# A routed expert kernel: five weight pieces held back instead of three, and one eighth of a layer moved in TensorE's order

## The diff under test

Three things are changed. Five pieces of the second expert are held back where three were, and the gathers are dealt out over five pieces; the threshold of a load rises by 9/4 tiles a piece where it rose by 11/6. Of tile 0's layer 2, the products of chunk 6 (three matmuls) go behind the transposes of tile 1's x, ahead of its layer 1. The two register loads of tile 2 move up behind layer 1 of tile 1, tile 2 is written out, and the loop begins at tile 3.

```diff
--- before.py
+++ after.py
@@ -739,9 +739,10 @@
                     mm = split3(ps_y[:], hT, c, wslice(a), wslice(a + EW), c == 0, c == HC - 1)
                 return mm
 
-            def layer1(t):
-                before = pe.value_load(tile_before[0:1, bass.ds(t, 1)], min_val=0, max_val=E - 1)
-                slot = pe.value_load(tile_slot[0:1, bass.ds(t, 1)], min_val=0, max_val=1)
+            def layer1(t, before=None, slot=None):
+                if before is None:
+                    before = pe.value_load(tile_before[0:1, bass.ds(t, 1)], min_val=0, max_val=E - 1)
+                    slot = pe.value_load(tile_slot[0:1, bass.ds(t, 1)], min_val=0, max_val=1)
                 pe.wait_ge(w_lo, (EW // CH) * before + F * D // (P * CH))
                 pe.wait_ge(m_xlo, t + 1)
                 for j in range(2):
@@ -775,6 +776,9 @@
 
             def expert_step(t, last=False):
                 layer1(t)
+                expert_rest(t, last)
+
+            def expert_rest(t, last=False):
                 slot = pe.value_load(tile_slot[0:1, bass.ds(t - 1, 1)], min_val=0, max_val=1)
                 layer2(t - 1, 0, slot)
                 turn_h(t, 0)
@@ -791,13 +795,18 @@
             turn_h(0, 1, first=True)
             layer2_first(0, 6)
             turn_x(1)
+            layer2_first(6, 7)
             pe.wait_ge(r_tables, 1)
             layer1_second()
+            second_before = pe.value_load(tile_before[0:1, 2:3], min_val=0, max_val=E - 1)
+            second_slot = pe.value_load(tile_slot[0:1, 2:3], min_val=0, max_val=1)
             turn_h(1, 0)
             turn_x(2)
-            layer2_first(6, HC).then_inc(m_y, 1)
+            layer2_first(7, HC).then_inc(m_y, 1)
             turn_h(1, 1)
-            with pe.Fori(2, MT - 1) as t:
+            layer1(2, second_before, second_slot)
+            expert_rest(2)
+            with pe.Fori(3, MT - 1) as t:
                 expert_step(t)
             expert_step(MT - 1, last=True)
             slot = pe.value_load(tile_slot[0:1, MT - 1:MT], min_val=0, max_val=1)
@@ -1411,15 +1420,15 @@
         @block.gpsimd
         def _(pool):
             PER = EW // CH
-            HELD = 3
-            HELD_GATHERS = [4, 6, 12, AHEAD]
+            HELD = 5
+            HELD_GATHERS = [4, 5, 6, 9, 15, AHEAD]
 
             def load(n, m, u, src):
 
                 if not (isinstance(n, int) and n < 2):
                     pool.wait_ge(w_lo, n - 1)
                 if isinstance(n, int) and n < 2 * PER - HELD:
-                    pool.wait_ge(scores, 2 * min(max(4, 11 * n // 6 - 1), TILES))
+                    pool.wait_ge(scores, 2 * min(max(4, 9 * n // 4 - 1), TILES))
                 pool.dma_start(stage[u][:], src).then_inc(w_in[u], 16)
 
             def convert(n, m, u, hi, lo):
```

## The computation

```python
def reference(q, k, v, w_gate, w_noise, noise, w1, w2, g_gate, g_val, g_out):
    # attention, 4 batches x 8 heads x 576 x 64, window 32; half of the heads with dilation 4
    p = softmax(where(mask, q @ k.T / 8, -1e9))
    x = (p @ v).transpose(0, 2, 1, 3).reshape(2304, 512)
    # 8 experts, two of them for each token
    nl = x @ w_gate + log1p(exp(x @ w_noise)) * noise
    top2, weight = argtop2(nl), softmax(top2_values(nl))
    out = zeros_like(x)
    for e in range(8):                       # w1[e] 512 x 1024, w2[e] 1024 x 512
        out[rows of e] += weight * (relu(x[rows of e] @ w1[e]) @ w2[e])
    # gated feed-forward, 512 -> 1536 -> 512
    return (silu(out @ g_gate) * (out @ g_val)) @ g_out      # all in float32
```

## Where the time went without the edit

| what | value |
|---|---|
| time, median of 3 runs | 1116.07 us (1115.63 to 1116.91) |
| profiled execution, its own time | 1111.89 us |
| span in the profile | 1109.9 us |
| TensorE matmuls busy | 1097.9 us, 99% of the span |
| TensorE clock granted | 9 tenths or more in all 40 slices |
| GpSimd busy | 477.4 us, 43% |
| loads of expert weights | 64 of 512 KB, 4.1 us from issue to landing |
| multiplications on GpSimd (L1428) | 82, mean 1904 ns |
| subtractions on GpSimd (L1430) | 82, mean 2404 ns |

### Its profile

The page is one execution under the profiler, slowest core; times in us unless marked ns, Lnnn a source line. Parts: engine busy times, 40 slices in busy tenths (PEclk is TensorE's granted clock), DMA queues, the critical chain, the costliest instruction groups (busy, mean ns, idle before and its releaser), DMA issues.

```text
span 1109.9 us, 19323 instructions
## 1 busy us (share of the span) xinstructions
PE 1097.9 (99%) x6351; PEld 959.1 (86%) x6352; DVE 402.0 (36%) x1064; ACT 284.1 (26%) x626; POOL 477.4 (43%) x331
## 2 busy tenths in 40 slices
PE   9999899999999999999999999999999999999998
PEld 7888778888888888888888889999999999999998
DVE  6778722222222222222222243433322423324322
ACT  7887112211111221221121132221211211211212
POOL 3863364888858493939776258120100200200000
PEclk9999999999999999999999999999999999999999
DMA  8996288876524242434434224020110200200000
GB/s 282 309 304 206 77 286 285 260 247 192 153 92 146 72 143 77 146 89 138 132 112 134 86 61 129 1 86 1 39 47 0 85 0 0 85 0 0 29 1 29
DMA packets 59589, 126.50 MB, mean 114 GB/s; under 512 B 7616, under 2 KB 19584, under 8 KB 59552
## 3 DMA queue, kind: packets, MB, share of 16 engines
q0 software_dynamic: 18128, 63.71, 19.3%
q1 hardware_dynamic: 29472, 40.60, 10.8%
q10 hardware_dynamic: 11952, 21.70, 5.9%
HBM read 92.95 MB, written 33.03 MB: 114 GB/s over the span
## 4 chain that ended last, share of the span: by engine, by line
PE 95%; DVE 2%; DMA 1%; ACT 0%; issue 0%; SPq 0%; DVEq 0%
PE bank L676 15%; PE bank L677 14%; PE bank L678 14%; PE wide L833 5%; PE wide L834 5%; PE wide L832 5%; PE bank L833 4%; PE bank L834 4%; PE bank L832 4%; PE wide L867 3%; PE wide L869 3%; PE wide L868 3%; PE wide L618 2%; PE wide L772 2%; PE bank L563 2%; PE bank L869 2%
## 5 line engine op out<-in xcount | busy, mean ns | idle before, releaser
L1428 POOL TENSOR_TENSOR wts<-stage,cfs 128x1024 fp32r<-128x1024 f32 x82 | 156.1, 1904 | 107.3 <-PE bank L678 95.1
L1430 POOL TENSOR_TENSOR wts<-stage,wts 128x1024 fp32r<-128x1024 f32 x82 | 197.1, 2404 | 6.4
L1131 DVE TENSOR_TENSOR hid<-wide,hid 128x512 fp32r<-128x512 f32 x86 | 59.4, 691 | 253.7 <-ACT hid L1324 253.7
L676 PE MATMUL bank<-wts,hid 128*128 (+1 forms) x344 | 138.2, 402 | 0.0
L1528 POOL DMA_INDIRECT rest<-ysort,posi x36 | 34.3, 953 | 241.0 <-PE bank L815 231.3
L1324 ACT CAST hid<-wide 128x512 fp32r<-128x512 f32 x86 | 50.5, 587 | 332.6 <-PE wide L772 308.0
L677 PE MATMUL bank<-wts,hid 128*128 (+1 forms) x344 | 135.4, 394 | 0.0
L678 PE MATMUL bank<-wts,hid 128*128 (+1 forms) x344 | 134.9, 392 | 0.0
L676 PE MATMUL bank<-wts,xin 128*128 x328 | 131.6, 401 | 1.0 <-issue 1.0
L677 PE MATMUL bank<-wts,xin 128*128 x328 | 129.3, 394 | 0.0
L678 PE MATMUL bank<-wts,xin 128*128 x328 | 127.7, 389 | 0.0
(11 more groups left out here) (177 smaller groups left out, 1866.2 us busy)
## 6 DMA issues: line engine op xcount, KB each, us to landing
stage<-wexp POOLq DMA_DIRECT2D x64, 512.0 KB, 4.1
ysort<-rest ACTq DMA_DIRECT2D x42, 256.0 KB, 2.1
xsort<-rest SPq DMA_DIRECT2D x40, 256.0 KB, 2.6
rest<-xsort ACTq DMA_DIRECT2D x40, 256.0 KB, 2.8
stage<-wffn POOLq DMA_DIRECT2D x18, 512.0 KB, 3.9
arena<-vt SPq DMA_DIRECT2D x24, 260.0 KB, 4.8
arena<-kt SPq DMA_DIRECT2D x24, 256.0 KB, 3.7
out<-rest SPq DMA_DIRECT2D x18, 256.0 KB, 3.8
```

The source lines that it names most:

```text
L676: pe.matmul(dst, lhs[:, 0, c, :], w_hi_at, start=first, stop=False)
L1131: nc.vector.tensor_tensor(hT[:, 1, cs, :], wide[0][:, half, :].rearrange("p (c i) -> p c i", c=4), hT[:, 0, cs, :].bitcast(F32), ALU.subtr ...
L1428: nc.gpsimd.tensor_tensor(hi, stage[u][:], cvec(K_ONE, 1).to_broadcast([P, CH]), ALU.mult).then_inc(w_hi, 1)
L1430: nc.gpsimd.tensor_tensor(lo, stage[u][:], hi.bitcast(F32), ALU.subtract).then_inc(w_lo, 1)
```

## Timing with the edit

Slower: a run takes 0.67% more time than it did.

The changed kernel takes 1122.11 us (median of 7 runs, 1118.95 to 1128.84) against 1116.07 us (7 runs, 1113.30 to 1118.49). The ratio is 1.0067, 95% interval 1.0044 to 1.0089: slower by 7.5 us (4.9 to 9.9; the two medians alone are 6.0 us apart). The profiled execution took 1122.11 us, its span is 1119.9 us.

The account below looks back on a forecast made before the run. The prediction took TensorE to bound the kernel where the change acts: 1116.07 us, less 1.0 us of TensorE gain, plus 0.6 us of overdrawn slack for the third expert's pieces, gave 1115.7 us, range 1113.9 to 1117.6.

Parts of the forecast that it names:

- this path: On GpSimd, two more conversions of 4.3 us come ahead of the third expert's pieces, whose first user is tile 10's layer 2.
- its slack: From the pieces' last conversion (256.74) to tile 10's layer 2 (near 261.2): 4.4 us, less TensorE's 1.0 us gain, so 3.4 us.
- TensorE's own gain: On TensorE, attention through tile 3's loop entry: 0.1 + 0.7 + 0.4 - 0.2 = 1.0 us less.
- the pieces would begin 4 us late: On GpSimd, the third expert's pieces begin 4 us after 197.33, the gathers' fixed waits on free buffers hiding part.
- The forecast had 0.6 us: At tile 10's layer 2: the late pieces likely overdraw the 3.4 us slack by 0.6 us, added to the time.
- its case for the slower side: Third expert's pieces 7 us late or more, stalling tile 10 about 3.6 us: 1118.7 us; slower by over 0.2% had chance 0.14.
- 0.7 us at the wait for tile 1's x: Layer 1 of tile 1 waits 1.00 us for x's high part; chunk 6's three matmuls fill 0.7 us of it.
- 0.4 us ahead of tile 2's layer 1: With registers loaded earlier, tile 2's layer 1 begins some 0.1 us after its x, saving another 0.4 us.
- 0.2 us given back at the loop's new entry: The loop's new entry at tile 3 may cost 0.2 us of TensorE's gain.
- the 0.1 us expected: In attention, spreading loads and making two pieces less wins about 0.1 us of TensorE's gaps in each stretch, counted as 0.1 us.

## Looking back

### Why the prediction was wrong

The change was forecast at 1115.7 us, no change, with a range up to 1117.6 us. It took 1122.11 us, slower by 0.67% (0.44 to 0.89%).

**The main cause.** Two more weight pieces held back from attention make the third expert's pieces 10.2 us late on GpSimd, and layer 2 of tile 10 on TensorE stands still for 6.9 us until the last of them is there, at 267 us; the matmuls behind the stall then cost another 1.7 us at a lower clock. With GpSimd's part of the change alone, that stall was 6.4 us and the time 1123.08 us against 1116.3 us. With the whole change, but the gathers that stand among the third expert's pieces dealt out over two experts, the stall was gone and the time was 1114.52 us, 10 us below the changed kernel.

**The step that failed: the delay.** The prediction named this path, its slack (3.4 us after TensorE's own gain) and its user, tile 10. It said that the pieces would begin 4 us late, because the gathers wait for free buffers anyway and the two conversions would hide in those waits. They began 10.2 us late. A block of one conversion pair, its load and the way to the next gather takes 5.6 us, and saves the 0.3 us of issue that else stands between two gathers: two blocks add 10.6 us. Up to the third expert's first piece the gathers waited 20.2 us for stored rows in ten waits before, and 17.3 us in three waits after. Each of these waits stands in the place of 0.3 us of issue, so beyond it they fell only from 17.2 to 16.4 us: 0.9 us was hidden. With 0.3 us of a later start, 10.6 - 0.9 + 0.3 = 10.0 of the 10.2 us are accounted for.

The waits also grew at one place: one gather waited 8.65 us where its counterpart had waited 2.32 us. It needed the store of a tile that SyncE issues behind a fill of 1.8 MB, and the fill stands behind the store of a tile whose gather had moved from 150.04 to 155.73 us. I had read the gathers as a chain of equal steps with four buffers and had not looked at the queue that frees the buffers. With the fill moved ahead of those stores, the waits beyond the issue were 13.1 us, so 4.1 us were hidden. The delay shrank from 9.9 to 6.6 us (both from the first held conversion), the stall to 3.8 us, and the time to 1119.36 us. That is still too late: the conversions' own time is the larger part.

**The size of the stall.** By the prediction's own slack the measured delay would give 10.2 - 3.4 = 6.8 us of stall; the trace has 6.88 us. So the slack was read well (its working, 255.5 us and 24 matmuls at 0.23 us, gives 261.0 us and not the 261.2 us written, and layer 2 of tile 10 began at 261.11 us before), and the stall's size follows from the delay alone. The forecast had 0.6 us, and its case for the slower side, pieces 7 us late, had 3.6 us and 1118.7 us: the right mechanism, undersized and judged too unlikely.

**A term that was left out: the clock.** During the stall the granted clock fell from 1.00 to 0.50 (from 2.4 to 1.2 GHz), and the first eight matmuls took 3.5 us where eight take 1.8 us at the full clock. This added 1.7 us. The Trainium skill, "TensorE: Matmul & The Clock Gate", section "What's actually happening", says that the array is throttled by default and that activity releases it; the trace agrees, with 0.50 in the last part of the 6.88 us in which TensorE was idle, and the full spacing again behind eight matmuls. A stall on TensorE that is several microseconds long is to be priced with its return to speed, and this price doesn't shrink with the stall: behind 6.88 us idle it was 1.7 us, behind the 6.42 us of GpSimd's part alone 2.5 us, and behind the 3.80 us with the fill moved 2.7 us (from the first matmul after the stall to layer 1 of tile 12 it is 8.2, 9.1 and 9.2 us, and 6.5 us in the kernel before).

**TensorE's own gain: the size came out, the way to it did not.** The forecast was 0.7 us at the wait for tile 1's x, 0.4 us ahead of tile 2's layer 1, and 0.2 us given back at the loop's new entry. In the profiled pair TensorE starts the experts' matmuls 0.3 us later than before (131.60 against 131.30 us) and is 0.9 us ahead when the stall begins: 1.2 us gained. After, these two places read:

```profile
137.34 0.49 PE L727 MATMUL bank<-wts,xin 128*128 x1 [0.29 <-issue]
145.66 0.50 PE L676 MATMUL bank<-wts,xin 128*128 x1 [0.77 <-issue]
```

The wait for tile 1's x did shrink, from 1.00 to 0.29 us, and layer 1 of tile 2 began 0.2 us after its x was ready, where it had been 0.6 us. But the two savings were not to be added. Tile 2's x came 13.8 us after the experts' first matmul, where it had come after 13.7 us, so no more than those 0.6 us could be won by the time layer 1 of tile 2 began. The idle time ahead of it grew from 0.43 to 0.77 us, and counted from the experts' first matmul it began only 0.2 us earlier (14.06 against 14.30 us). The larger part of the gain, 0.9 us, lies between layer 1 of tile 2 and that of tile 3, 12.14 us apart where it had been 13.07 us. Before, TensorE was idle there, after it isn't:

```profile
158.67 0.49 PE L676 MATMUL bank<-wts,xin 128*128 x1 [0.61 <-issue]
```

That the new order removed this gap isn't shown. With the whole change and the gathers thinned, so with TensorE's order and loop as changed, the same kind of gap stands one tile later:

```profile
176.56 0.49 PE L676 MATMUL bank<-wts,xin 128*128 x1 [0.70 <-issue]
```

With GpSimd's part alone there is one of 0.56 us at that tile too. What makes it stays open. So the 1.2 us agree with the forecast's 1.0 us partly by luck. With TensorE's part of the change alone the kernel took 1115.39 us, a ratio of 0.9992 (0.9973 to 1.0011), which fits 1 us and doesn't prove it.

**Attention gained nothing, nearly as forecast.** The two stretches of attention that were 34.60 of 34.70 us and 28.90 of 29.00 us busy on TensorE are at 34.36 and 28.68 us with the loads spread and fewer conversions. With TensorE's part alone, and so the old loads, they are at 33.85 and 28.79 us, so differences of this size come without a change of the loads. There was nothing to win where TensorE had hardly any gaps; the 0.1 us expected didn't come.

**What the timed difference adds up to.** In the profiled pair, the 6.1 us by which the matmul after the stall is late and the 1.7 us of lower clock make 7.8 us, constant to the end of the experts. The timed difference is 7.5 us (4.9 to 9.9).

### What to carry to other kernels

Work that is taken out of a stage where its engine had time to spare is added in front of whatever that engine does next: follow it to the first consumer whose weights or rows come just in time, and compare the delay with that slack, here 3.4 us against 10.2 us. When waits are expected to hide the added work, look at what ends each of them; a wait that ends with another engine's in-order queue moves along with the work instead of absorbing it. And price a stall on TensorE with the slow matmuls behind it, here 1.7 to 2.7 us. Last, two savings one behind the other on an engine add up only if what it waits for at the second place also comes earlier.

### What the runs showed of the hardware that was not expected

Three of the experiments' profiles (GpSimd's side of the change alone; the whole change with the thinned gathers; the whole change with the moved fill) have attention end 4 to 6 us late, and what stands out there is a meeting of VectorE with GpSimd. VectorE's product of 128x104 float32 and the sum behind it take 0.26 and 0.27 us in the kernel before, where GpSimd starts its piece after them:

```profile
94.07 0.26 DVE L932 TENSOR_TENSOR arena<-arena 128x104 f32<-128x104 f32 x1
94.36 0.27 DVE L933 TENSOR_TENSOR arena<-arena 128x104 f32<-128x104 f32 x1
94.84 1.89 POOL L1428 TENSOR_TENSOR wts<-stage,cfs 128x1024 fp32r<-128x1024 f32 x1 [1.50 <-DMA stage<-wexp]
```

With GpSimd's side of the change alone, the piece starts 0.06 us ahead of them:

```profile
93.36 1.89 POOL L1428 TENSOR_TENSOR wts<-stage,cfs 128x1024 fp32r<-128x1024 f32 x1 [0.65 <-DMA stage<-wexp]
93.42 1.96 DVE L932 TENSOR_TENSOR arena<-arena 128x104 f32<-128x104 f32 x1
...
95.33 2.35 POOL L1430 TENSOR_TENSOR wts<-stage,wts 128x1024 fp32r<-128x1024 f32 x1
95.41 2.39 DVE L933 TENSOR_TENSOR arena<-arena 128x104 f32<-128x104 f32 x1
...
99.01 0.55 PE L596 MATMUL bank<-cfs,arena 96*128 96x96 f32 x4 [2.51 <-DVE arena L1039]
```

Each of the two ends just after GpSimd's instruction (95.38 after 95.25, 97.80 after 97.68 us), so VectorE was shut out and not merely slowed. The two other profiles have it too, with 1.33 and 2.40 us (gathers thinned) and 1.93 and 2.39 us (fill moved). The Trainium skill, "SBUF — State Buffer", section "Who interferes with whom", says that a VectorE instruction with two SBUF inputs contends with a GpSimd instruction that reads SBUF, that the port pair which they share is an exclusive lock, and that the order of issue decides who blocks; the trace agrees, 1.96 and 2.39 us in place of 0.26 and 0.27 us. TensorE then waited 2.5 us, its granted clock was 0.50 from 100 to 106 us, and the first held conversion came at 139.95 us where it is at 135.27 us without the meeting.

Small differences in a load's landing seem to decide it: GpSimd waited 1.50 us for that load in one execution and 0.65 us in the other. The three profiled executions with the meeting are each the slowest of their kernel (1125.95, 1118.31 and 1123.65 us). Of those without it, the kernel before (1111.89 us) and TensorE's side alone (1111.54 us) are the fastest of theirs, and the changed kernel's (1122.11 us) is its median. So the meeting is a likely part of the spread of these kernels (1111.91 to 1120.72 us for the one before), which one profile each doesn't show. Both kernels issue that load behind the same scored tile. Whether the new schedule makes the meeting more frequent stays open; the kernel with the gathers thinned has the new schedule in attention and took 1114.52 us, so it can't cost much.
